# Feed-forward stage: turning the activations of groups 1 to 8 by transposing transfers instead of TensorE

### Which function is being tuned?

```python
# x comes from pooled attention and a top-1 mixture of experts, 4608 tokens x 512
def _moe2_ref(x, w_in, w_out):            # w_in 512 x 2048, w_out 2048 x 512, all float32
    h = x @ w_in
    g = h * (1.0 / (1.0 + np.exp(-h)))
    return (g @ w_out).astype(np.float32)
```

### Which lines change?

In groups 1 to 8, SP issues two transposing transfers, one for each 16-bit half of y (512 KB each), from the halves straight into yT, once the low halves are written. PE's transposes and ScalarE's copies stay for group 0 alone. The first hidden step of a group waits for the two transfers in place of the four copies. ScalarE and VectorE wait for the transfers of the previous group before they overwrite the halves. In yT the order becomes half, token block, column block, token, so a moving operand of a hidden matmul is four runs of 128 values in place of one of 512. On the queue of SP a group's order is now: store of the group before, the two transposing transfers, load of the group after next.

```diff
--- before.py
+++ after.py
@@ -1381,7 +1381,7 @@
 
     y_sb = sb("y_in", [P, GT * DM])
     y16 = [sb(f"y16_{h}", [P, GT * DM], F16) for h in range(2)]
-    yT = sb("yT", [P, 2, KC * 2 * GROUP], F16)
+    yT = sb("yT", [P, 2, 2 * GT * KC * P], F16)
     sig = [sb(f"sig{u}", [P, GROUP]) for u in range(2)]
     act_f = [sb(f"act_f{u}", [P, GROUP]) for u in range(2)]
     act16 = [[sb(f"act16_{h}_{u}", [P, GROUP], F16) for u in range(2)] for h in range(2)]
@@ -1414,6 +1414,7 @@
     ylow_done = sem("f_ylow_done")
     yT_ps = sem("f_yT_ps")
     yT_ready = sem("f_yT_ready")
+    yT_in = [sem(f"f_yT_in{h}") for h in range(2)]
     h_ps = sem("f_h_ps")
     sig_done = sem("f_sig_done")
     act_done = sem("f_act_done")
@@ -1465,11 +1466,28 @@
             sp.wait_ge(o_ready, GT * (g + 1))
             sp.dma_start(t.out[bass.ds(g * GROUP, GROUP), :].rearrange("(p j) n -> p j n", j=GT), o_sb[:]).then_inc(o_out, 16)
 
+        def turn(g):
+            sp.wait_ge(ylow_done, g + 1)
+            sp.sem_inc(passed, 1)
+            wait(sp, h_ps, FC2 * (g - 1))
+            sp.sem_inc(passed, 1)
+            par = g % 2
+            half = GT * KC * P
+            for h in range(2):
+                to = (yT[:, par, h * half:(h + 1) * half] if isinstance(g, int) else
+                      yT[:, bass.ds(par, 1), h * half:(h + 1) * half].rearrange("p o n -> p (o n)"))
+                sp.dma_start(to.rearrange("p (c s) -> p c s", s=P), y16[h][:], transpose=True).then_inc(yT_in[h], 16)
+
         load(0)
         load(1)
-        with sp.Fori(2, NG) as g:
-            load(g)
-            store(g - 2)
+        turn(1)
+        load(2)
+        with sp.Fori(1, NG - 2) as g:
+            store(g - 1)
+            turn(g + 1)
+            load(g + 2)
+        store(NG - 3)
+        turn(NG - 1)
         store(NG - 2)
         store(NG - 1)
         sp.wait_ge(o_out, 16 * NG)
@@ -1489,16 +1507,14 @@
         def spread(g):
 
             pe.wait_ge(ymax_done, g + 1)
-            wait(pe, yT_ready, KC * g)
+            if not (isinstance(g, int) and g == 0):
+                pe.wait_ge(yT_ready, KC)
             m.matmul(ps_t[:, 0, 0:2 * P].bitcast(F32), ymax[:].broadcast_to([P, P]), t.ident[:], start=True, stop=True).then_inc(ytop_ps, 1)
 
-        def turn(g, k):
-
-            if isinstance(g, int) and g == 0:
-                pe.wait_ge(first_low, k + 1)
-            elif k == 0:
-                pe.wait_ge(ylow_done, g + 1)
-            wait(pe, yT_ready, KC * g + k - 1)
+        def turn(k):
+
+            pe.wait_ge(first_low, k + 1)
+            wait(pe, yT_ready, k - 1)
             for h in range(2):
                 for j in range(GT):
                     at = (h * GT + j) * P
@@ -1508,7 +1524,8 @@
         def hidden(g, f):
             first = isinstance(g, int) and g == 0
             if f == 0 and not first:
-                pe.wait_ge(yT_ready, KC * (g + 1))
+                for h in range(2):
+                    pe.wait_ge(yT_in[h], 16 * g)
             wait(pe, act_done, FC2 * g + f - 1)
             if first:
                 pe.wait_ge(wi_low_done, f + 1)
@@ -1517,9 +1534,10 @@
                 if f == 0 and first:
                     pe.wait_ge(yT_ready, c + 1)
                 for wh, yh in ((0, 0), (0, 1), (1, 0)):
+                    rows = (yT[:, par, :] if isinstance(g, int) else
+                            yT[:, bass.ds(par, 1), :].rearrange("p o n -> p (o n)"))
                     mm = m.matmul(ps_h[:, f % 2, :], wi16[:, wh, c, f * P:(f + 1) * P],
-                                  yT[:, par, (2 * c + yh) * GROUP:(2 * c + yh + 1) * GROUP] if isinstance(g, int) else
-                                  yT[:, bass.ds(par, 1), (2 * c + yh) * GROUP:(2 * c + yh + 1) * GROUP].rearrange("p o s -> p (o s)"),
+                                  rows.rearrange("p (h j c s) -> p h j c s", h=2, j=GT, c=KC)[:, yh, :, c, :],
                                   start=(c == 0 and wh + yh == 0), stop=(c == KC - 1 and wh == 1))
             mm.then_inc(h_ps, 1)
 
@@ -1551,13 +1569,11 @@
                     output(g - 1, FC2 - 1)
                 if f == 2 and not last:
                     spread(g + 1)
-                if f in (7, 9, 11, 13) and not last:
-                    turn(g + 1, (f - 7) // 2)
 
         spread_weights()
         spread(0)
         for k in range(KC):
-            turn(0, k)
+            turn(k)
         groups(pe, step, lambda: output(NG - 1, FC2 - 1))
 
     @block.scalar
@@ -1566,20 +1582,14 @@
 
         def high(g):
             act.wait_ge(yscale_done, g + 1)
-            wait(act, yT_ps, KC * g)
+            act.wait_ge(yT_ps, KC)
+            wait(act, yT_in[0], 16 * (g - 1))
             a.activation(y16[0][:], y_sb[:], ACT.Copy, scale=yscale[:, 0:1]).then_inc(yhigh_done, 1)
 
-        def turned(g, k):
-            act.wait_ge(yT_ps, KC * g + k + 1)
-            if k == 0:
-                wait(act, h_ps, FC2 * (g - 1))
-            par = g % 2
-            src = ps_t[:, k % 2, :].bitcast(F32)
-            dst = yT[:].bitcast(F32)
-            w = GROUP
-            dst = (dst[:, par, k * w:(k + 1) * w] if isinstance(g, int) else
-                   dst[:, bass.ds(par, 1), k * w:(k + 1) * w].rearrange("p o s -> p (o s)"))
-            a.copy(dst, src).then_inc(yT_ready, 1)
+        def turned(k):
+            act.wait_ge(yT_ps, k + 1)
+            to = yT[:, 0, :].bitcast(F32).rearrange("p (n c s) -> p n c s", n=2 * GT, c=KC)
+            a.copy(to[:, :, k, :], ps_t[:, k % 2, :].bitcast(F32).rearrange("p (n s) -> p n s", n=2 * GT)).then_inc(yT_ready, 1)
 
         def sigmoid(g, f):
             act.wait_ge(h_ps, FC2 * g + f + 1)
@@ -1617,8 +1627,6 @@
                         wo_high(f + 1)
                 if f == 4 and not last:
                     high(g + 1)
-                if f in (7, 9, 11, 13) and not last:
-                    turned(g + 1, (f - 7) // 2)
 
 
         a.activation(warm[:], t.ident[:, 0:1], ACT.Sigmoid).then_inc(warmed, 1)
@@ -1632,7 +1640,7 @@
         act.wait_ge(first_high, KC)
         act.sem_inc(yhigh_done, 1)
         for k in range(KC):
-            turned(0, k)
+            turned(k)
         groups(act, step)
 
     @block.vector
@@ -1671,6 +1679,7 @@
 
         def low(g):
             dve.wait_ge(yhigh_done, g + 1)
+            wait(dve, yT_in[1], 16 * (g - 1))
             v.scalar_tensor_tensor(y16[1][:], y_sb[:], yscale[:, 0:1], y16[0][:], ALU.mult, ALU.subtract).then_inc(ylow_done, 1)
 
         def multiply(g, f):
```

### What did one profiled run look like?

One profiled execution on the slowest core, in us unless ns is written; L12 is line 12 of the kernel. 1 busy time (PEld: TensorE's weight loads), 2 busy tenths in 40 slices (PEclk: granted clock), 3 DMA queues, 4 the chain that ended last, 5 costly groups with the idle time before them and its releaser, 6 DMA issues.

```text
span 1554.5 us, 26761 instructions
## 1 busy us (share of the span) xinstructions
PE 1444.7 (93%) x8293; PEld 773.8 (50%) x8294; DVE 789.1 (51%) x1364; ACT 584.9 (38%) x867; POOL 218.8 (14%) x328
## 2 busy tenths in 40 slices
PE   5999965899899999999599999999999999999998
PEld 4988852444444445555244444444444444444443
DVE  3677787766777763333765433334252424333322
ACT  2555442553544553333254332322232322223222
POOL 5876420111111111111100000000000000000000
PEclk9999987999999999999889999999999999999999
DMA  9877725441444411111100000001010000000000
GB/s 297 238 227 237 243 79 187 144 152 39 148 149 149 149 41 47 47 41 48 61 28 28 28 28 27 27 10 44 0 54 0 27 27 27 27 27 0 27 1 27
DMA packets 49416, 123.89 MB, mean 80 GB/s; under 512 B 4432, under 2 KB 12624, under 8 KB 47056
## 3 DMA queue, kind: packets, MB, share of 16 engines
q1 hardware_dynamic: 39760, 91.55, 17.9%
q0 software_dynamic: 9600, 31.63, 5.8%
HBM read 91.35 MB, written 31.81 MB: 79 GB/s over the span
## 4 chain that ended last, share of the span: by engine, by line
PE 49%; DVE 1%; DMA 0%; ACT 0%; issue 0%; DVEq 0%; ACTq 0%
PE ps_hf L1520 24%; PE ps_o L1537 24%; PE ps_tf L1505 1%; DMA y_in<-y_rows 0%; PE ps_tf L1493 0%; DVE ymax L1651 0%; DVE o_sb L1702 0%; DVE act L1695 0%; DVE act_f L1680 0%; ACT sig L1588 0%; ACT act L1606 0%; DVE y L1736 0%; ACT y L1631 0%; DVEq L1793 0%; DVE ytop L1665 0%
## 5 line engine op out<-in xcount | busy, mean ns | idle before, releaser
L1520 PE MATMUL ps_hf<-yT,wi 128*128 (+1 forms) x1728 | 397.4, 380 | 0.0
L1537 PE MATMUL ps_o<-wo,act 128*128 128x512 f16 x1728 | 396.6, 380 | 0.8 <-DVE act L1695 0.8
L1680 DVE SCALAR_TENSOR_TENSOR act_f<-ps_hf,sig 128x512 f32<-128x512 f32 x144 | 99.5, 691 | 364.1 <-ACT sig L1588 364.1
L1537 PEld LDWEIGHTS ps_o<-wo,act 128*128 128x128 f16 x1728 | 168.7, 98 | 205.3 <-DVE act L1695 1.8
L1520 PEld LDWEIGHTS ps_hf<-yT,wi 128*128 128x128 f16 x1728 | 167.9, 98 | 195.2 <-issue 1.1
L1207 PE MATMUL ps_he<-w,xT_e 128*128 x960 | 223.8, 392 | 25.9 <-ACT xT_e L1282 15.5
L1588 ACT ACTIVATE sig<-ps_hf,h_scale 128x512 f32<-128x512 f32 x144 | 98.9, 687 | 377.0 <-PE ps_hf L1520 377.0
L1236 PE MATMUL ps_ye<-w,hT_e 128*128 x960 | 213.8, 380 | 1.3 <-ACT hT_e L1254 1.3
L1207 PEld LDWEIGHTS ps_he<-w,xT_e 128*128 128x128 f16 x960 | 94.9, 100 | 150.0 <-issue 48.2
L1695 DVE TENSOR_TENSOR act<-act_f,act 128x512 f16<-128x512 f32 x144 | 99.7, 693 | 106.7 <-ACT act L1606 106.7
L1236 PEld LDWEIGHTS ps_ye<-w,hT_e 128*128 128x128 f16 x960 | 92.1, 98 | 105.7 <-issue 1.8
(11 more groups left out here) (212 smaller groups left out, 1251.0 us busy)
## 6 DMA issues: line engine op xcount, KB each, us to landing
raw<-in_moe_w SPq DMA_DIRECT2D x16, 2048.0 KB, 8.3
x_sb<-x_sorted POOLq DMA_DIRECT2D x44, 258.0 KB, 3.0
raw<-in_k SPq DMA_DIRECT2D x12, 768.0 KB, 10.5
raw<-in_v SPq DMA_DIRECT2D x12, 768.0 KB, 14.0
y_in<-y_rows SPq DMA_DIRECT2D x9, 1024.0 KB, 4.9
out<-o_sb SPq DMA_DIRECT2D x9, 1024.0 KB, 3.8
w<-in_q SPq DMA_DIRECT2D x8, 640.0 KB, 8.3
w<-in_q SPq DMA_DIRECT2D x8, 512.0 KB, 5.7
```

What stands on the lines that cost most here:

```text
L1520: mm = m.matmul(ps_h[:, f % 2, :], wi16[:, wh, c, f * P:(f + 1) * P], yT[:, par, (2 * c + yh) * GROUP:(2 * c + yh + 1) * GROUP] if isinsta ...
L1537: mm = m.matmul(ps_o[:, j, :], act16[ah][f % 2][:, j * P:(j + 1) * P], wo16[:, wh, f, :], start=(f == 0 and ah + wh == 0), stop=(f == FC2 ...
L1680: v.scalar_tensor_tensor(act_f[f % 2][:], ps_h[:, f % 2, :], DOWN, sig[f % 2][:], ALU.mult, ALU.mult).then_inc(act_done, 1)
```

### How fast was the old version?

| | |
|---|---|
| time, median of 3 runs | 1557.97 us (1554.36 to 1558.69) |
| the profiled execution, its own time | 1556.03 us |
| its span in the trace | 1554.5 us |
| PE busy | 1444.7 us (93%) |
| VectorE (DVE) busy | 789.1 us (51%) |
| ScalarE (ACT) busy | 584.9 us (38%) |
| chain that ended last: PE L1520 and L1537 | 24% and 24% of the span |
| mean granted TensorE clock | 0.973 |

### Faster or slower?

New time over old: 0.9919, so faster.

| | before | after |
|---|---|---|
| time, median | 1558.14 us (1554.36 to 1558.69, 4 runs) | 1543.91 us (1543.19 to 1546.38, 4 runs) |
| ratio to before | | 0.9919, 95% interval 0.9900 to 0.9938 |
| span of the profiled execution | 1554.5 us | 1542.2 us |
| PE busy | 1444.7 us, 8293 matmuls | 1430.0 us, 8037 matmuls |
| ScalarE busy | 584.9 us | 566.7 us |

By the medians the kernel became 14.2 us faster; 1544 us had been predicted. The 256 matmul instructions that are gone are the 32 transposes of each of eight groups.

A forecast was written before the change was run, and what follows sets the result against it. The prediction took PE to bound the feed-forward, busy 84.90 of 84.90 us per group. Removing transposes saves 0.44 us a lot, 1.76 us a group, 14.1 us in eight groups: 1557.97 - 14.1 = 1543.9 us, predicted 1544 us, range 1540 to 1550 us.

The forecast's parts named there:

- TensorE sets the pace of the feed-forward: Feed-forward, whole group: PE busy 84.90 of 84.90 us at full clock, so what leaves its stream shortens the span.
- the 1.76 us forecast: Each group's PE stream: four lots of eight transposes leave it, at 0.44 us each, 1.76 us a group.
- A lot costs 0.44 us: Hidden steps on PE: 5.62 us with eight transposes, 5.18 us without; 14.1 us over the eight groups.
- ScalarE's copies are worth nothing: Feed-forward: ScalarE has 25.13 us of work in a group of 84.90 us, so dropping its copies gains nothing.
- The transfers hide in the 50.7 us: From low halves done at 1157.6 us to next group's first hidden matmul near 1208.3 us: transfers fit.
- The two transfers take 10 to 35 us: Transposing transfers of a group: estimated several times slower than a plain 1024 KB load's 4.9 us, yet still hidden.
- the chance of 0.17 given to a slower kernel: Whole kernel: chances given were faster 0.79, within 0.3% 0.04, slower 0.17.
- The way to the other side: Start of each of eight groups: transfers take say 95 us for both, some 44 us late, time near 1910 us.
- The moving operand in four runs of 128 values costs nothing: Hidden matmuls reading yT: the four-run moving operand was expected to cost nothing.

### Why was the prediction right?

The feed-forward takes its tokens in nine groups and needs each group's activations turned, that is transposed, before its first hidden matmul. The change takes the turning for groups 1 to 8 from TensorE and gives it to transposing transfers. Before, the kernel took 1558.14 us; now it takes 1543.91 us, 14.2 us less. The main cause is TensorE's own time for the transposes, 0.44 us for each of 32 lots of eight. With the transposes put back on TensorE alone, into PSUM that nobody read and with all else of the change kept, the kernel took 1556.56 us, 1.0002 of the kernel before, and a group 84.9 us as before.

- **TensorE sets the pace of the feed-forward, so the removed instructions come off the span in full: right.** It was busy without a gap at a granted clock of 1.00 before and after, in the stretches of a group shown. A group took 84.88 us before and 83.10 us after, 1.78 us less, against the 1.76 us forecast.
- **A lot costs 0.44 us (5.62 against 5.18 us from hidden start to hidden start), 32 lots 14.1 us: right.** The distances were taken from starts in the trace before. The duration shown there, 220 ns for one transpose, would have misled, because matmuls overlap in the pipeline: 256 x 0.220 us would have forecast a gain of 56 us. In the Trainium skill, the page "TensorE: Matmul & The Clock Gate", section "Wait — 56ns, not 53.3ns?", gives 55.6 ns from start to start for back-to-back matmuls of 128 columns at the higher clock; eight make 0.445 us as an estimate from that page, and the trace agrees with 0.44 us.
- **ScalarE's copies are worth nothing: right.** With 32 copies of 0.578 us put back on ScalarE alone, the kernel took 1544.11 us and a group 83.1 us. In the kernel before ScalarE works 25 of 85 us in a group, and its trace has no wait of TensorE between 860 and 1540 us.
- **The transfers hide in the 50.7 us between the writing of the low halves and the next group: right in its consequence.** The low halves are the last of the activations' two 16-bit halves to be written. The 50.7 us still held the four lots that the change removes, 1.76 us; in the changed kernel 48.6 us lie between the issue of the transfers and the first hidden matmul that needs them. With six pairs of transfers per group instead of one the kernel took 1543.41 us, with eighteen 1790.35 us, TensorE then waiting about 29 us for them ahead of each group. So the gap is real. At the 4.1 us per pair that both runs show, some eleven pairs would fill it, as an estimate.
- **The two transfers take 10 to 35 us: wrong, a mis-sized term.** They take about 5.7 us: each 512 KB lands 3.9 us after its issue, and the second is issued 1.8 us behind the first. The estimate started from the plain load of 1024 KB, which lands in 4.9 us, and made a transposing transfer several times slower for its small pieces. The pieces are small indeed: the packets under 512 B rose from 4432 to 37712 and the bytes by 8.39 MB, so 33280 packets of 252 B on average. But for the same 1024 KB the pair needs only 1.2 times the plain load's time. That the forecast time came out all the same owes nothing to this term: anything that fits into the gap gives 1544 us. It bore on the chance of 0.17 given to a slower kernel. Repeated over and over, a pair takes 4.15 us (74.70 us for 18), which is 1.05 MB / 4.15 us = 253 GB/s. In the Trainium skill, the page "DMA: Bandwidth & Descriptors", section "Latency and other measured facts", gives 261 GB/s as the effective rate of a transposing transfer whose middle dimension isn't contiguous, and about 350 to 400 GB/s for the contiguous case; the measured 253 GB/s is within 3% of the first figure, but no run here varied the layout, and that this is such a transfer isn't shown. In the Trainium skill, the page "VectorE: DVE Perf Modes", section "The three transpose paths", prices a 128x128 bf16 block by the DMA crossbar at 1309 ns; sixteen blocks in a row would be 21 us as an estimate from that page, where the trace has 3.9 us for sixteen blocks in one transfer. The measurement decides: that price can't be multiplied by the number of blocks in one instruction.
- **The way to the other side, transfers of 95 us for both and a time near 1910 us: did not happen, and its sum was too high by the gain.** 44 us late in each of eight groups is 352 us; the 1910 us puts them on top of the old time, while the removed transposes still come off, which gives 1896 us. The mechanism is the one that eighteen pairs showed: TensorE waits ahead of each group, there for 29 us, and restarts slowly, about 2 us per group, which the sum left out.
- **The moving operand in four runs of 128 values costs nothing: right.** Twelve hidden matmuls take 2.59 us from their first start to the start behind them with one run of 512 values before (1178.91 - 1176.32) and with four runs after (1172.92 - 1170.33). The rows before:
```profile
1176.32 2.75 PE L1520 MATMUL ps_hf<-yT,wi 128*128 x12
...
1178.91 2.75 PE L1537 MATMUL ps_o<-wo,act 128*128 128x512 f16 x12
```

### What carries over to other kernels?

Where TensorE is busy without a gap at its full clock, an instruction taken from it is worth the distance between starts that it filled, not the duration in its row; that distance can be read by comparing a step with it and a step without it. Work that has tens of microseconds until it is wanted and only rearranges data, 16-bit here, can go to transposing transfers, and what decides is the gap between the last producer and the first consumer against issue plus landing, here 48.6 against 5.7 us. The same change would lose where that gap is shorter than the transfers, as with eighteen pairs, and then more than the wait itself, as the restart is slow.

### What did the runs show of the hardware that was not expected?

- Transposing transfers of 512 KB in packets of some 250 B ran at 253 GB/s from SBUF to SBUF, each issued when the one before it of its half had landed, so that two were in flight. Whether that wait or the DMA engines set this rate, no run separates; the DMA share read 1.14 meanwhile. With six pairs ScalarE and VectorE had 22.68 and 30.72 us of work in the stretch of a group, with one 22.67 and 30.73 us.
- Matmuls were not slowed beside them. The first row is 41.6 us of the run with eighteen pairs, with the transfers running all the time, the second the same stretch of the changed kernel with none (length, busy us of PE, PEld, DVE, ACT, POOL, clock, DMA share, GB/s):
```profile
1166.00:1207.60 41.60, 41.60 (x194) 18.83 (x193) 11.17 (x17) 10.46 (x17) 0.00 (x0) 1.00 1.14 254
```
```profile
1166.00:1207.60 41.60, 41.60 (x194) 18.91 (x193) 11.25 (x17) 10.44 (x16) 0.00 (x0) 1.00 0.00 0
```
- A wait costs TensorE more than its length. With eighteen pairs, twelve matmuls after 28 us without work took 4.70 us instead of 2.59 us. The granted clock explains it, as windows of this run show (same columns; TensorE has no work from 1213 to 1241 us, and the fourth row is the twelve matmuls):
```profile
1213.00:1218.00 5.00, 0.00 (x0) 0.00 (x0) 0.37 (x1) 0.00 (x0) 0.00 (x0) 1.00 1.18 245
1218.00:1222.00 4.00, 0.00 (x0) 0.00 (x0) 0.00 (x0) 0.00 (x0) 0.00 (x0) 0.50 1.08 238
1222.00:1241.00 19.00, 0.00 (x0) 0.00 (x0) 0.00 (x0) 0.00 (x0) 0.00 (x0) 0.50 1.14 249
1241.00:1245.70 4.70, 4.68 (x12) 1.76 (x13) 0.00 (x0) 0.00 (x0) 0.00 (x0) 0.54 0.49 197
1245.70:1250.00 4.30, 4.30 (x21) 1.96 (x20) 2.24 (x4) 1.30 (x2) 0.00 (x0) 1.00 0.00 0
```
  The clock fell to its lower level, 1.2 GHz, while TensorE stood without work, stayed there through nearly all of the twelve matmuls (0.54), and was back at 2.4 GHz behind them. At half the clock, twelve would take twice 2.59 us, 5.2 us as an estimate; 4.70 us fits a clock that rose towards their end.
